# Gate logits from one fp32 product instead of three bf16 parts, and a reordered first choice of an expert

## The chip, the cores and the metric

The kernel runs on one core of a Trainium2 chip. The metric is the device time of one execution in microseconds (us). It took 1074.28 us (median of three runs, 1072.13 to 1075.72).

## The reference

Three stages follow one another. A decayed linear attention over 4 batches, 8 heads, 768 steps and head size 64:

```
for t in range(S):
    state = gamma * state + outer(k[t], v[t])
    y[t] = scale * q[t] @ state
```

Its output, 3072 tokens of 512 values (`x`), goes through a mixture of experts with a fixed capacity. All 3072 x 8 logits are gone through in falling order, and a token goes to the first expert that still has room (384 places each):

```
logits = x @ w_gate                    # 512 x 8
for idx in argsort(-logits.flatten()):
    tok, e = idx // E, idx % E
    if assigned[tok] >= 0 or counts[e] >= cap: continue
    assigned[tok] = e; counts[e] += 1
for e in range(E):
    out[mask_e] = relu(x[mask_e] @ w1[e]) @ w2[e]
```

Last comes a dense layer pair with an ELU between, `elu(x @ w_in) @ w_out`, with 2048 inner values. Since the logits decide an order, they have to be as precise as fp32.

## The kernel before, in words

The work has three stretches.

**Attention with gate (0 to 141 us).** The 3072 tokens are 24 tiles of 128; six tiles form one batch. TensorE (PE) runs a written order, one turn n of a loop for each tile: `transpose_x(n-2)` (four transposes of the finished tile into bank 6), `score(n+1)`, `add_state(n)`, `gate(n-2)` (logits into columns of the same bank 6), `attend(n)`, which is first a product with the state and then one with the masked scores. The last tile of a batch has no `add_state`, the first no product with the state. The result of `attend` lies transposed in bank 4 or 7. The gate takes it from there in three bf16 parts: ScalarE (ACT) rounds it to the high part (`round_high`), VectorE (DVE) subtracts (`take_rest`), ACT rounds the rest (`round_middle`), DVE subtracts again (`take_low`). `gate` then makes 16 small bf16 products with the parts of the gate weights, and DVE adds the two column groups into `lg` (`keep_logits`). `transpose_x(n)` waits for the logits of tile n-1 to be out of bank 6 (`lg_ev`). ACT also copies the fp32 result to `x_T` (`keep_xT`), from which PE transposes, evacuates the transposed tile (`evacuate_x`) and stores it to DRAM. DVE masks the scores (`mask_scores`) and adds up the state (`next_state`); GpSimd (POOL) decays keys, queries and state and splits the dense weights `w_in`. SP issues the loads, three buffers deep.

**First choice of an expert (141 to 187 us).** DVE picks the best expert of each token and builds digit masks of the keys; PE counts; a loop of eight rounds finds the threshold. `finish_a1` to `finish_b2` settle which expert closes first and at which place each token stands. Four one-hot matrices of 128 x 768 elements (`onehots`) and 24 small products (`index_group`) turn this into row indices, `indices` puts them together, and POOL gathers the 384 rows with three indirect DMAs (`gather`). PE meanwhile multiplies dummies (`keep_clock`), then transposes the gathered rows.

**Eight experts in turn (187 us to the end).** Each turn multiplies 384 tokens through w1, w2, w_in and w_out on PE, which is nearly always at work there, while the other engines choose the next expert beside it. This code is not changed.

Each engine runs its instructions in the order in which they are written; semaphores (`wait_ge`, `then_inc`) tie the engines together.

Of the kernel before, what the change touches and what calls it, by code (L numbers as in the profile page):

```python
# [18 lines left out]
BF16 = mybir.dt.bfloat16  # L19
F16 = mybir.dt.float16  # L20
# [6 lines left out]
P = 128  # L27
# [67 lines left out]
def build(nc, dims, qk, kv, w_gate, w1, w2, w_in, w_out, consts, out, cols):  # L95
# [21 lines left out]
    with ExitStack() as ctx:  # L117
# [27 lines left out]
        def sb_early(name, shape, dt=F32):  # L145
# [11 lines left out]
        x_out = [sb_early(f"x_out{r}", [P, DM]) for r in range(2)]  # L157
        x_parts = [[sb_early(f"x_part{r}{z}", [P, KT, P], BF16) for z in "hml"] for r in range(2)]
        x_rest = sb_early("x_rest", [P, DM])[:, :]
        w_gate_hm = sb_early("w_gate_hm", [P, KT, 2 * E], BF16)  # L160
        w_gate_l = sb_early("w_gate_l", [P, KT, E], BF16)
        w_gate_rest = sb_early("w_gate_rest", [P, KT, E])
        w_gate_sb = sb_early("w_gate_sb", [P, KT, E])
# [15 lines left out]

        lg_second = sb("lg_second", [P, E])  # L180
        lg = sb("lg", [P, TILES, E])
# [41 lines left out]
        payload = sb("payload", [P, TILES, TB], F16)  # L223
        onehot = [sb(f"onehot{r}", [P, TPG, P], F16) for r in range(2)]
        idx_f = sb("idx_f", [P, TB])
        idx_next = sb("idx_next", [P, TB], U32)
# [16 lines left out]
            sem("kdec_ok"), sem("qdec_ok"), sem("sdec_ok"), sem("st_done"), sem("state_ok"))  # L243
        av_done, xt_sb, tr_done, x_ev, xt_h, xt_r, xt_m, xt_l, lg_done, lg_ev = (
            sem("av_done"), sem("xt_sb"), sem("tr_done"), sem("x_ev"), sem("xt_h"), sem("xt_r"), sem("xt_m"), sem("xt_l"),
            sem("lg_done"), sem("lg_ev"))
        init_ok = sem("init_ok")
# [136 lines left out]
        def _(pe):  # L384
# [55 lines left out]
            def gate(n):  # L440

                pe.wait_ge(x_ev, n + 1)
                high, middle, low = x_parts[n % 2]
                for part, have in ((high, xt_h), (middle, xt_m)):
                    pe.wait_ge(have, n + 1)
                    for j in range(KT):
                        mm(gate_cols(n, 2 * E), part[:, j, :], w_gate_hm[:, j, :], start=(part is high and j == 0), stop=False)
                for j in range(KT):
                    mm(gate_cols(n, E), high[:, j, :], w_gate_l[:, j, :], start=False, stop=False)
                pe.wait_ge(xt_l, n + 1)  # L450
                for j in range(KT):
                    last = mm(gate_cols(n, E), low[:, j, :], w_gate_hm[:, j, 0:E], start=False, stop=(j == KT - 1))
                last.then_inc(lg_done, 1)
# [14 lines left out]
            for n in range(TILES + 1):  # L468
                if n == 2:
                    pe.wait_ge(c_ld, 16)  # L470
                if n >= 2:
                    transpose_x(n - 2)
                if n < TILES - 1:
                    score(n + 1)
                if n < TILES and goes_on(n):
                    add_state(n)
                if n >= 2:
                    gate(n - 2)
                if n < TILES:
                    attend(n)  # L480
            transpose_x(TILES - 1)
            gate(TILES - 1)

# [36 lines left out]
            def index_group(s, g):  # L520
                pe.wait_ge(payload_ok, s + 1)
                pe.wait_ge(onehot_ok, s * GROUPS + g + 1)
                for t in range(TPG):
                    last = mm(bank[6][:, 64 + g * TB:64 + g * TB + TB], onehot[g % 2][:, t, :], payload[:, g * TPG + t, :],
                              start=(t == 0), stop=(t == TPG - 1))
                last.then_inc(idxp_done, 1)
# [98 lines left out]

            pe.wait_ge(init_ok, 2)
            with pe.Fori(0, DIGITS) as n:
                count(n)
                spread(n)
            totals(0)  # L630
            bases(0)
            for m in range(GROUPS):
                index_group(0, m)
            keep_clock(4)
            for j in range(KT):
# [10 lines left out]
        def _(act):  # L646
            def copy(o, i):
                return nc.scalar.activation(o, i, ACT.Copy)  # L648

            def round_high(n):  # L650

                act.wait_ge(av_done, n + 1)
                wait(act, lg_done, n - 1)
                copy(x_parts[n % 2][0].rearrange("p k t -> p (k t)"), xT_bank(n)[:, :]).then_inc(xt_h, 1)

            def keep_xT(n):

                wait(act, tr_done, n - 1)
                act.wait_ge(xt_r, n + 1)
                copy(x_T[n % 2][:, :], xT_bank(n)[:, :]).then_inc(xt_sb, 1)  # L660

            def round_middle(n):

                copy(x_parts[n % 2][1].rearrange("p k t -> p (k t)"), x_rest).then_inc(xt_m, 1)

# [16 lines left out]
            for n in range(TILES + 1):  # L682
                if n >= 1:
                    round_high(n - 1)
                if n >= 2:
                    evacuate_x(n - 2)
                if n >= 1:
                    keep_xT(n - 1)
                    round_middle(n - 1)
                if n >= 2:  # L690
                    store_x(n - 2)
                if n < TILES and feature_tile(n) is not None:
                    split_w_in(feature_tile(n))
# [72 lines left out]
            split_a(0, 0, 0)  # L766
            split_a(1, 1, 0)
            for j in range(KT):
                evacuate_slot(0, j)
# [9 lines left out]
        def _(dve):  # L779
# [17 lines left out]
            def keep_logits(n):  # L797

                dve.wait_ge(lg_done, n + 1)
                logits = gate_cols(n, 2 * E)  # L800
                link(vec.tensor_copy(lg_second[:, :], logits[:, E:2 * E]))
                vec.scalar_tensor_tensor(out=lg[:, n, :], in0=logits[:, 0:E], scalar=0.0,
                                         in1=lg_second[:, :], op0=ALU.add, op1=ALU.add).then_inc(lg_ev, 1)

            def take_rest(n):

                dve.wait_ge(xt_h, n + 1)
                wait(dve, xt_l, n)
                high = x_parts[n % 2][0].rearrange("p k t -> p (k t)")
                vec.tensor_tensor(x_rest, xT_bank(n)[:, :], high, ALU.subtract).then_inc(xt_r, 1)  # L810

            def take_low(n):

                dve.wait_ge(xt_m, n + 1)
                _, middle, low = [part[:, :, :].rearrange("p k t -> p (k t)") for part in x_parts[n % 2]]
                vec.tensor_tensor(low, x_rest, middle, ALU.subtract).then_inc(xt_l, 1)

# [23 lines left out]
            for n in range(TILES):  # L841
                if n >= 1:
                    take_rest(n - 1)
                if n < TILES - 1:
                    mask_scores(n + 1)
                if n >= 1:
                    take_low(n - 1)
                if goes_on(n):
                    next_state(n)
                if n >= 2:  # L850
                    keep_logits(n - 2)
                if n == 0:
                    dve.wait_ge(gate_ld, 16)

                    w_high, w_middle = w_gate_hm[:, :, 0:E], w_gate_hm[:, :, E:2 * E]
                    link(vec.tensor_copy(w_high, w_gate_sb[:, :, :]))
                    link(vec.tensor_tensor(w_gate_rest[:, :, :], w_gate_sb[:, :, :], w_high, ALU.subtract))
                    link(vec.tensor_copy(w_middle, w_gate_rest[:, :, :]))
                    link(vec.tensor_tensor(w_gate_l[:, :, :], w_gate_rest[:, :, :], w_middle, ALU.subtract))
            dve.wait_ge(c_ld, 16)  # L860
            take_rest(TILES - 1)

            vec.memset(ones_b[:, :], 1.0)
            vec.memset(ones_h[:, :], 1.0)
            vec.memset(free[:, :], 1.0)
            link(vec.tensor_copy(lower_b[:, :], const("lower")))
            vec.memset(zeros[:, :], 0.0).then_inc(init_ok, 1)
# [147 lines left out]
            def onehots(s, g):  # L1015

                if g >= 2:
# [3 lines left out]
                                  ALU.is_equal).then_inc(onehot_ok, 1)  # L1021

            def split_a(i, slot):

                dve.wait_ge(wa_hi, slot * N1 + i + 1)
                vec.tensor_tensor(wa[i % 2][1][:, :, :], w1_raw[:, :, i * P:i * P + P], wa[i % 2][0][:, :, :].bitcast(F32),
                                  ALU.subtract).then_inc(wa_lo, 1)
# [82 lines left out]
            best_experts(most_tiles)  # L1110
            take_low(TILES - 1)
            keep_logits(TILES - 2)
# [26 lines left out]
            for m in range(GROUPS):  # L1139
                onehots(0, m)  # L1140
            close_expert()
            indices(0)
            begin_stage()
            make_keys()
            masks()
            split_a(0, 0)
            split_a(1, 0)
            for j in range(KT):
                split_slot(0, j)
# [132 lines left out]
```

## Time and profile before

| | |
|---|---|
| median of three runs | 1074.28 us |
| the profiled execution, its span | 1074.6 us, 1072.8 us |
| PE at work over the span | 94% |
| DVE, ACT, POOL | 61%, 47%, 37% |
| mean granted TensorE clock | 0.977 of 2.4 GHz |
| attention stretch, first tile loaded to last `attend` | 6.5 to 141.5 us |
| first choice, to the first transpose of gathered rows | 141.5 to 187.0 us |

The shares are means over three stretches with different limits. PE is at 94% because the expert turns fill it; in the attention stretch and above all in the first choice it has gaps. So a change in those two stretches has to be read there, from what PE waits for. In the lists, a row gives the start, the duration, the engine, the line, what is written from what, how many instructions are merged in the row, and in brackets how long the engine had been idle and who ended that. PE rows count two instructions for each fp32 product (`x8` for four of them) and one for each bf16 product or transpose.

### The profile page before, as it was taken

How to read it: one execution, taken by the hardware profiler on the slowest of the kernel's cores; microseconds unless marked ns; L12 is line 12 of the kernel's file. 1: busy time of each engine (PE TensorE's matmuls, PEld its weight loads, DVE VectorE, ACT ScalarE, POOL GpSimd, SP SyncE). 2: the span in 40 equal slices, each digit the busy share in tenths (PEclk: the TensorE clock that was granted, in tenths of full speed). 3: DMA queues.
4: the chain of work that ended last, by engine and by line, in shares of the span. 5: the costliest groups of instructions: out<-in, count | busy, mean ns of one | idle time of the engine just before them, and what ended most of it. 6: DMA issues, size and time to landing. Idle time of an engine off the chain costs nothing. (4 is left out here: it accounts for less than half of the span.)

```text
span 1072.8 us, 19678 instructions
## 1 busy us (share of the span) xinstructions
PE 1004.5 (94%) x6870; PEld 884.4 (82%) x6870; DVE 650.2 (61%) x1622; ACT 506.3 (47%) x1025; POOL 396.5 (37%) x316
## 2 busy tenths in 40 slices
PE   7888843999999999999999999999999999999996
PEld 5667632988988888889888888888888888899995
DVE  5777767557655765577556755675558556752321
ACT  3444420445543555355536552655255635563653
POOL 5666611223432344134423442243324332434233
PEclk9999975999999999999999999999999999999998
DMA  8887833204100410041003100230014000500000
GB/s 311 278 265 254 298 129 108 79 1 158 30 30 0 156 29 29 0 156 29 29 0 124 61 27 2 83 103 6 23 41 145 0 29 2 184 0 31 1 1 30
DMA packets 32757, 87.53 MB, mean 82 GB/s; under 512 B 3280, under 2 KB 3408, under 8 KB 32720
## 3 DMA queue, kind: packets, MB, share of 16 engines
q1 hardware_dynamic: 25424, 68.16, 18.3%
q0 software_dynamic: 3840, 12.59, 3.6%
q10 hardware_dynamic: 3456, 6.29, 1.5%
q8 instruction: 24, 0.39, 0.2%
q14 instruction: 13, 0.11, 0.0%
HBM read 74.44 MB, written 12.58 MB: 81 GB/s over the span
## 5 line engine op out<-in xcount | busy, mean ns | idle before, releaser
L554 PE MATMUL bank<-sb_yTh,sb_w_in_h 128*128 128x384 f32 x512 | 177.0, 346 | 0.0
L556 PE MATMUL bank<-sb_yTh,sb_w_in_l 128*128 128x384 f32 x512 | 172.2, 336 | 0.0
L1223 POOL TENSOR_TENSOR sb_wb0l<-sb_w_out_raw,sb_wb0h 128x512 fp32r<-128x512 f32 x64 | 89.8, 1403 | 222.6 <-ACT sb_wb0h L648 222.6
L555 PE MATMUL bank<-sb_yTl,sb_w_in_h 128*128 128x384 f32 x512 | 171.8, 335 | 0.0
L1223 POOL TENSOR_TENSOR sb_wb1l<-sb_w_out_raw,sb_wb1h 128x512 fp32r<-128x512 f32 x64 | 87.8, 1372 | 144.1 <-ACT sb_wb1h L648 144.0
L1040 DVE SCALAR_TENSOR_TENSOR bank<-bank,sb_h_pos 128x384 f32<-128x384 f32 x128 | 72.2, 564 | 96.1 <-ACT bank L734 93.5
L730 ACT ACTIVATE sb_h_neg<-bank 128x384 f32<-128x384 f32 x128 | 62.7, 490 | 79.3 <-PE bank L556 78.1
L554 PEld LDWEIGHTS bank<-sb_yTh,sb_w_in_h 128*128 128x128 f32 x512 | 96.3, 188 | 3.3
L555 PEld LDWEIGHTS bank<-sb_yTl,sb_w_in_h 128*128 128x128 f32 x512 | 96.3, 188 | 2.4
L556 PEld LDWEIGHTS bank<-sb_yTh,sb_w_in_l 128*128 128x128 f32 x512 | 96.1, 188 | 0.0
L1223 POOL TENSOR_TENSOR sb_wb1l<-sb_w_raw,sb_wb1h 128x512 fp32r<-128x512 f32 x32 | 41.0, 1283 | 105.6 <-ACT sb_wb1h L648 105.6
L1223 POOL TENSOR_TENSOR sb_wb0l<-sb_w_raw,sb_wb0h 128x512 fp32r<-128x512 f32 x32 | 41.2, 1286 | 87.2 <-ACT sb_wb0h L648 87.1
L734 ACT ACTIVATE bank<-sb_h_neg 128x384 f32<-128x384 f32 x128 | 63.5, 496 | 4.0
L731 ACT ACTIVATE sb_h_pos<-bank 128x384 f32<-128x384 f32 x128 | 62.6, 489 | 0.0
L936 DVE TENSOR_REDUCE sb_most<-bank 128x15 f32<-128x120 f32 x56 | 15.7, 280 | 65.5 <-PE bank L508 65.5
L823 DVE TENSOR_TENSOR sb_scores<-bank,sb_tables 128x512 f32<-128x512 f32 x48 | 30.9, 686 | 33.3 <-PE bank L397 33.3
L554 PE MATMUL bank<-sb_xTh,sb_wa0h 128*128 128x384 f32 x128 | 46.0, 360 | 0.0
L554 PE MATMUL bank<-sb_xTh,sb_wa1h 128*128 128x384 f32 x128 | 45.1, 353 | 0.0
L1019 DVE TENSOR_TENSOR sb_onehot<-sb_consts,sb_row_in 128x768 f16<-128x768 f32 x32 | 44.4, 1432 | 0.0
L556 PE MATMUL bank<-sb_xTh,sb_wa0l 128*128 128x384 f32 x128 | 43.6, 340 | 0.0
L555 PE MATMUL bank<-sb_xTl,sb_wa0h 128*128 128x384 f32 x128 | 43.5, 340 | 0.0
L556 PE MATMUL bank<-sb_xTh,sb_wa1l 128*128 128x384 f32 x128 | 43.0, 336 | 0.0
(253 smaller groups left out, 2656.2 us busy)
## 6 DMA issues: line engine op xcount, KB each, us to landing
sb_w_raw<-in_moe_w SPq DMA_DIRECT2D x14, 2048.0 KB, 10.4
sb_qk_in<-in_qk SPq DMA_DIRECT2D x24, 512.0 KB, 6.0
sb_kv_in<-in_kv SPq DMA_DIRECT2D x24, 512.0 KB, 4.1
x_rows<-sb_x_out ACTq DMA_DIRECT2D x24, 256.0 KB, 5.2
sb_w_in_raw<-in_w_in SPq DMA_DIRECT2D x16, 256.0 KB, 4.0
sb_w_out_raw<-in_w_out SPq DMA_DIRECT2D x16, 256.0 KB, 6.5
sb_w_raw<-in_moe_w SPq DMA_DIRECT2D x4, 1024.0 KB, 6.3
sb_tables<-in_consts SPq DMA_DIRECT2D x1, 774.0 KB, 4.9
```

The lines of the kernel that those rows point to most:

```text
L554: mm(o, high[:, j, :], a[0][:, j, :], start=(j == 0), stop=False)
L555: mm(o, high[:, j, :], a[1][:, j, :], start=False, stop=False)
L556: last = mm(o, low[:, j, :], a[0][:, j, :], start=False, stop=(j == KT - 1))
L730: nc.scalar.activation(h_neg[i % 2][:, :], h, ACT.Relu, scale=-1.0).then_inc(neg_ok, 1)
L731: nc.scalar.activation(h_pos[i % 2][:, :], h, ACT.Relu).then_inc(neg_ok, 1)
L734: nc.scalar.activation(h, h_neg[i % 2][:, :], ACT.Exp, scale=-1.0).then_inc(exp_ok, 1)
L823: vec.tensor_tensor(scores[n % 2][:, at], bank[2 * (n % 2) + z][:, :], table("decay")[:, at], ALU.mult).then_inc(masked, 1)
L936: link(vec.tensor_reduce(most[:, :], bank[6][:, SUMS].rearrange("p (e t) -> p t e", e=E), AX, ALU.max))
L1019: vec.tensor_tensor(onehot[g % 2][:, :, :], const("iota").unsqueeze(1).broadcast_to([P, TPG, P]), row_in[:, g * TPG:g * TPG + TPG].unsquee ...
L1040: vec.scalar_tensor_tensor(out=h, in0=h, scalar=1.0, in1=h_pos[i % 2][:, :], op0=ALU.subtract, op1=ALU.add).then_inc(elu_ok, 1)
L1223: gp.tensor_tensor(wb[i % 2][1][:, :], raw, wb[i % 2][0][:, :].bitcast(F32), ALU.subtract).then_inc(wb_lo, 1)
```

## The change

The three bf16 parts go. The gate is one fp32 product from `x_T`, the fp32 copy of the transposed result, with the fp32 gate weights; the logits of a tile leave bank 6 by one copy, which now stands ahead of `next_state`. The last tile's gate stands ahead of its transposes. In the first choice the one-hots compare fp16 with fp16, in a layout in which the six tiles of a group lie innermost; the iota for it is written once into `o_rows`. `indices` stands ahead of `close_expert`, and there are seven dummies instead of four.

```diff
             def gate(n):
-                pe.wait_ge(x_ev, n + 1)
-                high, middle, low = x_parts[n % 2]
-                for part, have in ((high, xt_h), (middle, xt_m)):
-                    pe.wait_ge(have, n + 1)
-                    for j in range(KT):
-                        mm(gate_cols(n, 2 * E), part[:, j, :], w_gate_hm[:, j, :], start=(part is high and j == 0), stop=False)
+                if n < TILES - 1:
+                    pe.wait_ge(x_ev, n + 1)
+                pe.wait_ge(xt_sb, n + 1)
                 for j in range(KT):
-                    mm(gate_cols(n, E), high[:, j, :], w_gate_l[:, j, :], start=False, stop=False)
-                pe.wait_ge(xt_l, n + 1)
-                for j in range(KT):
-                    last = mm(gate_cols(n, E), low[:, j, :], w_gate_hm[:, j, 0:E], start=False, stop=(j == KT - 1))
+                    last = mm(gate_cols(n, E), x_T[n % 2][:, P * j:P * j + P], w_gate_sb[:, j, :], start=(j == 0), stop=(j == KT - 1))
                 last.then_inc(lg_done, 1)
...
+            gate(TILES - 1)
             transpose_x(TILES - 1)
-            gate(TILES - 1)
...
-                    last = mm(bank[6][:, 64 + g * TB:64 + g * TB + TB], onehot[g % 2][:, t, :], payload[:, g * TPG + t, :],
+                    which = onehot_first[g % 2][:, :, t] if first else onehot[g % 2][:, t, :]
+                    last = mm(bank[6][:, 64 + g * TB:64 + g * TB + TB], which, payload[:, g * TPG + t, :],
...
-            keep_clock(4)
+            keep_clock(7)
...
-            def round_high(n):
+            def keep_xT(n):
                 act.wait_ge(av_done, n + 1)
                 wait(act, lg_done, n - 1)
-                copy(x_parts[n % 2][0].rearrange("p k t -> p (k t)"), xT_bank(n)[:, :]).then_inc(xt_h, 1)
-            def keep_xT(n):
-                wait(act, tr_done, n - 1)
-                act.wait_ge(xt_r, n + 1)
                 copy(x_T[n % 2][:, :], xT_bank(n)[:, :]).then_inc(xt_sb, 1)
-            def round_middle(n):
-                copy(x_parts[n % 2][1].rearrange("p k t -> p (k t)"), x_rest).then_inc(xt_m, 1)
...
             def keep_logits(n):
                 dve.wait_ge(lg_done, n + 1)
-                logits = gate_cols(n, 2 * E)
-                link(vec.tensor_copy(lg_second[:, :], logits[:, E:2 * E]))
-                vec.scalar_tensor_tensor(out=lg[:, n, :], in0=logits[:, 0:E], scalar=0.0,
-                                         in1=lg_second[:, :], op0=ALU.add, op1=ALU.add).then_inc(lg_ev, 1)
+                vec.tensor_copy(lg[:, n, :], gate_cols(n, E)).then_inc(lg_ev, 1)
...
             for n in range(TILES):
-                if n >= 1:
-                    take_rest(n - 1)
                 if n < TILES - 1:
                     mask_scores(n + 1)
-                if n >= 1:
-                    take_low(n - 1)
+                if n >= 2:
+                    keep_logits(n - 2)
                 if goes_on(n):
                     next_state(n)
-                if n >= 2:
-                    keep_logits(n - 2)
...
+            vec.tensor_copy(iota_first, const("iota").unsqueeze(2).broadcast_to([P, P, TPG]))
...
+            def onehots_first(g):
+                if g >= 2:
+                    dve.wait_ge(idxp_done, g - 1)
+                if g == 0:
+                    link(vec.tensor_copy(row_h[:, :], row_in[:, :]))
+                vec.tensor_tensor(onehot_first[g % 2], iota_first,
+                                  row_h[:, g * TPG:g * TPG + TPG].unsqueeze(1).broadcast_to([P, P, TPG]),
+                                  ALU.is_equal).then_inc(onehot_ok, 1)
...
             for m in range(GROUPS):
-                onehots(0, m)
+                onehots_first(m)
+            indices(0)
             close_expert()
-            indices(0)
```

Not shown: the buffers of the parts and the splitting of the gate weights go, PE waits for the last `evacuate_x` before it counts, and PE, ACT and DVE get waits on loads and splits that are long done by then.

PE, one full turn of the attention loop (`sb_x_T` is the fp32 copy, `sb_x_part1h`, `m`, `l` the bf16 parts). Before:

```order
L437 MATMUL bank<-sb_consts,sb_x_T 128x128 x4
L397 MATMUL bank<-sb_qk_in 128x128 x8
L409 MATMUL bank<-sb_kv_in,sb_k_dec 64x64 x8
L447 MATMUL bank<-sb_w_gate_hm,sb_x_part1h 128x16 x4
L447 MATMUL bank<-sb_w_gate_hm,sb_x_part1m 128x16 x4
L449 MATMUL bank<-sb_w_gate_l,sb_x_part1h 128x8 x4
L452 MATMUL bank<-sb_w_gate_hm,sb_x_part1l 128x8 x4
L423 MATMUL bank<-sb_q_dec,sb_state 128x128 x4
L427 MATMUL bank<-sb_scores,sb_kv_in 64x128 x8
```

PE, the same turn after the change:

```order
L433 MATMUL bank<-sb_consts,sb_x_T 128x128 x4
L393 MATMUL bank<-sb_qk_in 128x128 x8
L405 MATMUL bank<-sb_kv_in,sb_k_dec 64x64 x8
L442 MATMUL bank<-sb_w_gate_sb,sb_x_T 128x8 x4
L419 MATMUL bank<-sb_q_dec,sb_state 128x128 x4
L423 MATMUL bank<-sb_scores,sb_kv_in 64x128 x8
```

Sixteen bf16 products become four fp32 products in the same place of the turn.

DVE, one full turn of the attention loop. Before:

```order
L810 TENSOR_TENSOR sb_x_rest<-bank,sb_x_part0h 128x512
L823 TENSOR_TENSOR sb_scores<-bank,sb_tables 128x512 x2
L816 TENSOR_TENSOR sb_x_part0l<-sb_x_rest,sb_x_part0m 128x512
L837 TENSOR_TENSOR sb_state<-sb_state_dec,bank 64x4x64 x2
L801 COPY sb_lg_second<-bank 128x8
L802 SCALAR_TENSOR_TENSOR sb_lg<-bank,sb_lg_second 128x8
```

DVE, the same turn after the change:

```order
L788 TENSOR_TENSOR sb_scores<-bank,sb_tables 128x512 x2
L781 COPY sb_lg<-bank 128x8
L802 TENSOR_TENSOR sb_state<-sb_state_dec,bank 64x4x64 x2
```

Two subtractions of 512 elements and one small addition are gone, and the logits leave the bank ahead of the state.

DVE in the first choice, from the last payload column to the first instruction after the indices (`sb_over` starts `close_expert`). Before:

```order
L1007 CAST sb_payload<-sb_pos_t 128x24
L1019 TENSOR_TENSOR sb_onehot<-sb_consts,sb_row_in 128x768 x4
L990 TENSOR_SCALAR sb_over<-sb_pos 128x24
L991 TENSOR_SCALAR sb_taken<-sb_pos 128x24
L992 TENSOR_TENSOR sb_taken<-sb_taken,sb_over 128x24
L993 TENSOR_TENSOR sb_free<-sb_free,sb_taken 128x24
L997 TENSOR_SCALAR sb_ceil_e<-sb_closing 128x8
L998 TENSOR_SCALAR sb_ceil_e<-sb_ceil_e 128x8
L999 TENSOR_TENSOR sb_lg<-sb_lg,sb_ceil_e 128x192
L1011 TENSOR_REDUCE sb_idx_f<-bank 128x3
L1012 TENSOR_SCALAR sb_idx_next<-sb_idx_f 128x3
```

DVE, the same place after the change:

```order
L960 CAST sb_payload<-sb_pos_t 128x24
L981 CAST sb_row_h<-sb_row_in 128x24
L982 TENSOR_TENSOR sb_onehot<-sb_o_rows,sb_row_h 128x768 x4
L964 TENSOR_REDUCE sb_idx_f<-bank 128x3
L965 TENSOR_SCALAR sb_idx_next<-sb_idx_f 128x3
L943 TENSOR_SCALAR sb_over<-sb_pos 128x24
```

One small cast is added ahead of the one-hots, and the seven instructions of `close_expert` moved from ahead of the indices to behind them.

## Rows read from the trace of the kernel before

**Rows 1.** Stretches: us, then busy us of each engine, PE clock, DMA share, GB/s

```profile
80.00:100.00 20.00, 16.65 (x265) 14.22 (x264) 14.60 (x26) 9.27 (x18) 13.55 (x12) 1.00 0.83 268
120.00:140.00 20.00, 15.96 (x254) 13.66 (x252) 14.04 (x26) 9.37 (x18) 12.69 (x11) 1.00 0.93 337
```

**Rows 2.** Waits from 17 to 142 us: waiter, releaser, us in total, times, longest

```profile
PE bank L437 <- DVE sb_lg L802: 22.2, 21, 1.2
...
PE bank L409 <- issue: 1.1, 1, 1.1
```

**Rows 3.** PE in order of time, one full turn of the attention loop

```profile
113.74 0.63 PE L437 MATMUL bank<-sb_consts,sb_x_T 128*128 128x128 f32 x4 [1.10 <-DVE sb_lg L802]
...
116.00 0.26 PE L447 MATMUL bank<-sb_w_gate_hm,sb_x_part1h 128*128 128x16 bf16 x4
...
116.42 1.14 PE L423 MATMUL bank<-sb_q_dec,sb_state 128*128 128x128 f32 x8
117.49 1.09 PE L427 MATMUL bank<-sb_scores,sb_kv_in 128*64 128x128 f32 x16
119.72 0.52 PE L437 MATMUL bank<-sb_consts,sb_x_T 128*128 128x128 f32 x3 [1.14 <-DVE sb_lg L802]
```

**Rows 4.** DVE in order of time, the same turn

```profile
116.69 1.72 DVE L816 TENSOR_TENSOR sb_x_part0l<-sb_x_rest,sb_x_part0m 128x512 bf16<-128x512 f32 x1
...
119.41 0.17 DVE L802 SCALAR_TENSOR_TENSOR sb_lg<-bank,sb_lg_second 128x8 f32<-128x8 f32 x1
```

**Rows 5.** Lines L423 and L447: duration of one, ns min/median/max, first and last start

```profile
L423 PEld LDWEIGHTS bank<-sb_q_dec,sb_state x160: 186/192/192, 15.0 to 140.1; 128*128 128x128 f32 x160
L423 PE MATMUL bank<-sb_q_dec,sb_state x160: 275/275/377, 15.0 to 140.2; 128*128 128x128 f32 x160
...
L447 PEld LDWEIGHTS bank<-sb_w_gate_hm,sb_x_part0h x48: 95/96/99, 20.6 to 142.8; 128*128 128x128 bf16 x48
```

**Rows 6.** PE in order of time, from the last attend to the second half count

```profile
141.42 0.66 PE L437 MATMUL bank<-sb_consts,sb_x_T 128*128 128x128 f32 x4
142.77 0.26 PE L447 MATMUL bank<-sb_w_gate_hm,sb_x_part0h 128*128 128x16 bf16 x4 [0.69 <-ACT sb_x_out L648]
...
151.22 0.46 PE L489 MATMUL bank<-sb_mask,sb_stand 128*8 128x15 bf16 x12 [2.49 <-DVE sb_mask L900]
```

**Rows 7.** DVE in order of time, the same stretch

```profile
145.75 0.33 DVE L880 TENSOR_TENSOR sb_pick<-sb_pick 128x176 f32<-128x176 f32 x1
...
148.38 0.17 DVE L801 COPY sb_lg_second<-bank 128x8 f32<-128x8 f32 x1 [0.29 <-PE bank L452]
```

**Rows 8.** All engines in order of time, one-hots to the gathered rows

```profile
174.23 3.56 DVE L1019 TENSOR_TENSOR sb_onehot<-sb_consts,sb_row_in 128x768 f16<-128x768 f32 x4
...
177.94 0.30 PE L524 MATMUL bank<-sb_payload,sb_onehot 128*128 128x3 f16 x6 [0.57 <-DVE sb_onehot L1019]
...
178.09 5.57 PE L463 MATMUL bank<-sb_consts 128*128 128x448 f32 x8
...
179.44 0.17 DVE L1012 TENSOR_SCALAR sb_idx_next<-sb_idx_f 128x3 uint32<-128x3 f32 x1
...
187.03 2.82 PE L535 MATMUL bank<-sb_consts,sb_xg 128*128 128x128 f32 x12 [3.37 <-DMA sb_xg<-x_rows,sb_idx_next]
```

**Rows 9.** Line L1049, 193 to 215 us: duration of one, ns min/median/max

```profile
L1049 DVE SCALAR_TENSOR_TENSOR sb_hid0l<-bank,sb_hid0h x2: 551/554/557, 194.0 to 204.7; 128x384 fp32r<-128x384 f32 x2
```

**Rows 10.** Stretches around the dummies and the gathered rows, columns as in rows 1

```profile
183.00:184.00 1.00, 0.66 (x2) 0.00 (x0) 0.97 (x3) 0.00 (x0) 0.70 (x1) 1.00 0.77 209
...
192.50:193.00 0.50, 0.50 (x3) 0.50 (x3) 0.00 (x0) 0.00 (x0) 0.00 (x0) 0.50 1.04 397
193.00:194.00 1.00, 1.00 (x8) 1.00 (x7) 0.00 (x1) 0.53 (x2) 0.00 (x0) 1.00 1.06 391
```

**Rows 11.** PE in order of time, second hidden block and the count after it

```profile
193.27 0.34 PE L554 MATMUL bank<-sb_xTh,sb_wa1h 128*128 128x384 f32 x1
...
195.47 0.35 PE L502 MATMUL bank<-sb_mask,sb_stand 128*32 128x60 bf16 x6
```

More of the change, by code:

```diff
@@ L157, in build @@
         x_out = [sb_early(f"x_out{r}", [P, DM]) for r in range(2)]
[L158 to L162, printed above, removed]
         w_gate_sb = sb_early("w_gate_sb", [P, KT, E])
@@ L178, in build @@
         h_pos = [sb(f"h_pos{r}", [P, CAP]) for r in range(2)]
-        lg_second = sb("lg_second", [P, E])
         lg = sb("lg", [P, TILES, E])
@@ L224, in build @@
         onehot = [sb(f"onehot{r}", [P, TPG, P], F16) for r in range(2)]
+        onehot_first = [o[:, :, :].rearrange("p t q -> p (t q)").rearrange("p (q t) -> p q t", t=TPG) for o in onehot]
+        iota_first = o_rows[:, 0, 0:P * TPG // 2].bitcast(F16).rearrange("p (q t) -> p q t", t=TPG)
+        row_h = sb("row_h", [P, TILES], F16)
         idx_f = sb("idx_f", [P, TB])
@@ L243, in build @@
             sem("kdec_ok"), sem("qdec_ok"), sem("sdec_ok"), sem("st_done"), sem("state_ok"))
-        av_done, xt_sb, tr_done, x_ev, xt_h, xt_r, xt_m, xt_l, lg_done, lg_ev = (
-            sem("av_done"), sem("xt_sb"), sem("tr_done"), sem("x_ev"), sem("xt_h"), sem("xt_r"), sem("xt_m"), sem("xt_l"),
-            sem("lg_done"), sem("lg_ev"))
+        av_done, xt_sb, tr_done, x_ev, lg_done, lg_ev = (
+            sem("av_done"), sem("xt_sb"), sem("tr_done"), sem("x_ev"), sem("lg_done"), sem("lg_ev"))
         init_ok = sem("init_ok")
@@ L470, in _ @@
                     pe.wait_ge(c_ld, 16)
+                    pe.wait_ge(gate_ld, 16)
                 if n >= 2:
@@ L522, in index_group @@
                 pe.wait_ge(onehot_ok, s * GROUPS + g + 1)
+                first = isinstance(s, int) and s == 0
                 for t in range(TPG):
-                    last = mm(bank[6][:, 64 + g * TB:64 + g * TB + TB], onehot[g % 2][:, t, :], payload[:, g * TPG + t, :],
+                    which = onehot_first[g % 2][:, :, t] if first else onehot[g % 2][:, t, :]
+                    last = mm(bank[6][:, 64 + g * TB:64 + g * TB + TB], which, payload[:, g * TPG + t, :],
                               start=(t == 0), stop=(t == TPG - 1))
@@ L626, in _ @@
             pe.wait_ge(init_ok, 2)
+            pe.wait_ge(x_ev, TILES)
             with pe.Fori(0, DIGITS) as n:
@@ L683, in _ @@
                 if n >= 1:
-                    round_high(n - 1)
+                    keep_xT(n - 1)
                 if n >= 2:
                     evacuate_x(n - 2)
-                if n >= 1:
-                    keep_xT(n - 1)
-                    round_middle(n - 1)
-                if n >= 2:
                     store_x(n - 2)
@@ L767, in _ @@
             split_a(1, 1, 0)
+            act.wait_ge(win_lo, N2)
             for j in range(KT):
@@ L799, in keep_logits @@
                 dve.wait_ge(lg_done, n + 1)
-                logits = gate_cols(n, 2 * E)
-                link(vec.tensor_copy(lg_second[:, :], logits[:, E:2 * E]))
-                vec.scalar_tensor_tensor(out=lg[:, n, :], in0=logits[:, 0:E], scalar=0.0,
-                                         in1=lg_second[:, :], op0=ALU.add, op1=ALU.add).then_inc(lg_ev, 1)
[L805 to L816, printed above, removed]
+                vec.tensor_copy(lg[:, n, :], gate_cols(n, E)).then_inc(lg_ev, 1)
             def mask_scores(n):
@@ L841, in _ @@
             for n in range(TILES):
-                if n >= 1:
-                    take_rest(n - 1)
                 if n < TILES - 1:
                     mask_scores(n + 1)
-                if n >= 1:
-                    take_low(n - 1)
+                if n >= 2:
+                    keep_logits(n - 2)
                 if goes_on(n):
                     next_state(n)
-                if n >= 2:
-                    keep_logits(n - 2)
[L852 to L859, printed above, removed]
             dve.wait_ge(c_ld, 16)
-            take_rest(TILES - 1)
             vec.memset(ones_b[:, :], 1.0)
@@ L1110, in _ @@
             best_experts(most_tiles)
-            take_low(TILES - 1)
             keep_logits(TILES - 2)
@@ L1147, in _ @@
             split_a(1, 0)
+            dve.wait_ge(win_lo, N2)
             for j in range(KT):
```

## Prediction

> **What bounds the kernel now.** I read the stretches first, then the waits of the attention stretch, then the instructions in order of time at the places of the edit. The expert turns (from 187 us on) hold PE all but full and their code stays, so only what lies before them, and how they start, can move.
>
> In the attention stretch PE is busy 16 to 17 of 20 us, and the DMA engines at a share of 0.83 for 268 GB/s [rows 1]. The waits name the hole: the transposes of L437 stand 21 times, 22.2 us in all, until DVE has written `lg` in L802 [rows 2]. One turn shows how. PE starts its transposes at 113.74, has its gate at 116.00, the product with the state at 116.42, the one with the scores at 117.49, and would be ready at about 118.6. It starts the next turn at 119.72, 1.14 us later [rows 3]. DVE was late because `take_low`, 1.72 us long, and then `next_state` stood ahead of the logits, which it writes only at 119.41 although the gate ended near 116.5 [rows 4]. So a turn is 5.98 us, 4.84 of PE work and 1.14 of waiting on a DVE queue.
>
> After the last tile, PE is at the mercy of DVE until the one-hots, and then of the gather [rows 6 to 8].
>
> **The change, part by part.** The sum is made against the profiled execution, 1074.6 us, which is 0.3 above the median of the runs.
>
> *A. The wait on the logits.* After the change, DVE copies the logits as soon as the gate is done and the masks are out. From the gate's end to the next transposes lie the two products, 2.2 us [rows 3], and the copy is an instruction of 0.17, so the wait is gone: -22.2. `next_state` now stands behind the copy. The next to need the state is the product with the state one turn later, some 4.3 us behind it, so that is covered. What is late next is PE itself: no other wait of PE in this stretch came to more than 1.1 [rows 2]. The gate still waits for `evacuate_x`, but that copy now has one ACT copy of 0.6 us ahead of it, and the scores and `add_state` lie between (2.26 us from transposes to gate, rows 3), which hides it.
>
> *The price of the fp32 gate.* Four fp32 products are eight weight loads and eight passes. The trace of before shows no fp32 product with so few columns. The same weights (128 x 128 fp32) with 128 columns make up L423, four products in 1.07 us (116.42 to 117.49, rows 3), and fewer columns can't take longer: upper bound 1.07, unless loads and passes stop overlapping (a rival). From below, the sixteen bf16 products take 0.42 (116.00 to 116.42), half as many instructions would take 0.21. A weight load lasts 192 ns in fp32 and 96 in bf16 [rows 5], so I am near the upper end and take 0.97, 0.55 more than now. Gates of 22 tiles stand ahead of the last `attend`: +12.1.
>
> The Trainium skill ("TensorE: Matmul & The Clock Gate", section "LDWEIGHTS (loading the stationary operand)") gives a load of 128 columns as 128 / 1.2 ns, and its section on fast weight load says that this mode does not serve fp32. That speaks against the change in kind, as the two durations of rows 5 do. As an estimate from its figure eight loads are 0.85 us, and the sum below would be 2.8 us lower.
>
> *The start.* `add_state` of tile 2 stood 1.1 us [rows 2], because POOL's decay of the keys was queued behind a split of `w_in` whose rounded half ACT delivered behind three copies of the gate's parts. Two of these go: -1.1. (If POOL is held by its loads instead, 0.)
>
> A is -22.2 + 12.1 - 1.1 = -11.2.
>
> *B. After the last `attend`.* Counted from the transposes at 141.42, the second half of the first count starts at 151.22, 9.80 later [rows 6]. After the change the gate of tile 22 still starts 1.35 in (142.77, rows 6) and ends, with the drain, at about 2.4. Copy and link bring DVE to `stands` at 2.65. From `stands` (145.75) to the count there are 5.47 us in the trace; 0.29 of them waited for the last gate [rows 7], which now follows the one before and is done by 3.5; one instruction less is another 0.2. That gives 2.65 + 4.98 = 7.63, a gain of 2.2. The new iota copy of 768 elements (0.89 us, a quarter of L1019's 3.56 in rows 8) falls before the gate of tile 22 ends, when DVE waits anyway; without that cover it costs its 0.9.
>
> *C. The indices.* Before: 174.23 (first one-hot) to 179.61 (indices written), 5.38 us, of which the one-hots take 3.56 [rows 8]. After: the cast 0.2, four one-hots, 0.45 for the last group on PE (one-hots end 177.79, products 178.24), then 0.06 and the two instructions of `indices`, 0.38. The 1.4 us of `close_expert` fall behind and are covered by the gather, which lands 7.4 us after the indices. The cost of an fp16 one-hot isn't in the trace. It lies between 0.17, what the smallest instruction takes, and 0.89, no gain. If two elements go per step it is as an instruction of 384 elements, 0.55 long in L1049 [rows 9], about 0.05 less when back to back as in L1019. I take 0.50, since operand sizes halve. Sum 0.2 + 2.0 + 0.45 + 0.44 = 3.09: -2.3. With 0.89 it is -0.7.
>
> *D. The dummies and the clock.* Before, four dummies (178.09, 5.57 us, rows 8) brought the clock to full by 183 us, but PE then stood until 187.03, and the clock is at 0.50 until 192.5 and full only from 193 [rows 10]. So all transposes and the first hidden block ran at half clock; from 187.03 to the count at 195.47 it is 8.44 us [rows 8, 11]. After the change the gather lands 7.9 us after the last index product. Seven dummies are 7 x 1.4 = 9.8 at half clock; if the clock rises as it did before, under 5 us in, the rest takes half, 7.3 in all. PE then stands under 1 us and the clock stays full. With a later rise the dummies run up to half a us into the gathered rows; I allow 0.1. At full clock the first piece comes through ACT and DVE at about 1.1, three more splits of 0.55 (L1049) end near 2.8 to 3.3, the last three products take 0.5, the second block 2.2 (193.27 to 195.47, at full clock): 6.0 against 8.44, so -2.4, and with the dummies -2.3. Bounds: 0 (the clock falls as before) and -2.9 (half of the 5.8 us at half clock).
>
> **The sum:** 11.2 + 2.2 + 2.3 + 2.3 = 18.0 us; 1074.6 - 18.0 = 1056.6 us.
>
> **The rivals.**
>
> *The weight loads don't overlap.* If each of the eight loads takes its full 192 ns before the next begins, the gate is 1.52: +24.2 instead of +12.1, and 0.55 lost again in B, so 1069.3. Against it: eight such loads and passes fit in 1.07 us in L423.
>
> *Slower than before.* The same place, one step further: load and pass of each of the eight follow one another, 192 + 275 ns [rows 5], a gate of 3.7 us. Then A is 22.2 + 1.1 - 22 x 3.3 = +50 and B loses 2.8 and becomes +0.6: about 1121 us. It decides from the point where a gate costs more than 1.7 us (30.1 us of savings over 23 gates is 1.3 above 0.42). For it: the accumulation over four products into one small column group, with nothing between to hide it. Against it: the bf16 gates accumulate alike and show no such steps.
>
> *The loads become the bound.* About 1.5 MB go per tile; at 5.1 us a turn that is 292 GB/s, more than the 268 of now, at a share of some 0.9. If the DMA engines gave no more than 268, the scores would wait for `qk_in` and A would be lost but for the start: 1066.7. Against it: 337 GB/s between 120 and 140 us [rows 1].
>
> *The gate is cheaper than I take it.* At 0.42, as now, A is -23.3 and B -2.7: 1044. A turn would then want about 330 GB/s, which is at the edge of what rows 1 show.
>
> *Strided one-hots.* PE now takes its weights for an index group every sixth element. If each of the six loads then takes 192 ns instead of about 50 [rows 8, 5], the four groups (1.15 us each) outlast the one-hots, and C is 0.2 + 0.5 + 4.6 + 0.5 = 5.8 against 5.38: 1059.3 instead of 1056.6. The Trainium skill ("SBUF — State Buffer", section "Specifications (TRN2)") says that an access which crosses to a new 16-byte line pays a penalty, and steps of 12 bytes would cross nearly each time. No row of before reads weights with a step.
>
> *The change does nothing:* the wait on L802 stays because DVE is held elsewhere. DVE loses about 3 us of work in each turn, so I give that no chance of its own.
>
> **How the numbers follow.** My case 0.66, with a range of its own from 1052 to 1061 (gate 0.85 to 1.07, one-hots 0.5 to 0.89, clock). Strided one-hots 0.10 (1059, inside it). Loads without overlap 0.07 (1069), DMA 0.05 (1067), cheaper gate 0.10 (1044 to 1052), slower 0.02 (1121). For 8 in 10 I reach halfway into the cheaper gate and up to the DMA case: 1049 to 1066. A measurement of this kernel can tell 0.3%, 3.2 us. All cases but the slower one lie over 3.2 us below 1074.3; with a remainder for mixtures: faster 0.95, same 0.03, slower 0.02.
>
> **What will show it.** Right: no wait of the transposes on `lg`, PE without gaps in a turn of about 5.4 us, a gate of 0.85 to 1.07 from its first product to the next line, the last `attend` ending near 130 us; one-hots of 0.5, indices about 3.1 after the first cast, the clock full when the gathered rows are transposed. Wrong: a gate of over 1.2 us or under 0.6, PE waiting for `qk_in`, POOL's decays or `state` in the turns, index groups longer than the one-hots, or the clock at half at the first hidden block.

## The result and the profile after

The changed kernel takes 1065.53 us (median of 4, 1064.65 to 1066.35) against 1073.91 before (4 runs): a ratio of 0.9922, interval 0.9902 to 0.9942. The profiled execution took 1064.73 us with a span of 1062.9. It is faster, clear of the noise, but by 8.4 us (9.9 between the profiled executions) where 18.0 were forecast.

In the attention stretch all went as forecast. Stretches, columns as in [rows 1]:

```profile
80.00:100.00 20.00, 20.00 (x253) 17.54 (x254) 7.39 (x18) 5.96 (x10) 13.67 (x13) 1.00 0.88 288
100.00:120.00 20.00, 20.00 (x264) 17.50 (x262) 8.61 (x21) 6.14 (x11) 14.15 (x13) 1.00 0.93 315
```

By these rows PE has no idle time left. The two waits of [rows 2] are gone. From 17 to 128 us PE's list holds one line, a wait of the gate that stood in the list before too, at 0.7 us:

```profile
PE bank L442 <- ACT sb_x_out L642: 0.7, 1, 0.7
```

PE over one turn, in order of time, answering to [rows 3]:

```profile
102.21 0.66 PE L433 MATMUL bank<-sb_consts,sb_x_T 128*128 128x128 f32 x4
...
104.51 1.06 PE L442 MATMUL bank<-sb_w_gate_sb,sb_x_T 128*128 128x8 f32 x8
...
105.42 1.14 PE L419 MATMUL bank<-sb_q_dec,sb_state 128*128 128x128 f32 x8
...
106.49 1.09 PE L423 MATMUL bank<-sb_scores,sb_kv_in 128*64 128x128 f32 x16
...
107.52 0.33 PE L433 MATMUL bank<-sb_consts,sb_x_T 128*128 128x128 f32 x1
```

A turn is 5.31 us (102.21 to 107.52) and was 5.98; the gate, from its start to the next line's, takes 0.91 (104.51 to 105.42). The tail and the first choice, PE and DVE in order of time, answering to [rows 6] and [rows 8]:

```profile
127.77 0.66 PE L433 MATMUL bank<-sb_consts,sb_x_T 128*128 128x128 f32 x4
...
135.23 0.46 PE L480 MATMUL bank<-sb_mask,sb_stand 128*8 128x15 bf16 x12 [2.26 <-DVE sb_mask L853]
...
158.25 0.17 DVE L981 CAST sb_row_h<-sb_row_in 128x24 f16<-128x24 f32 x1
158.45 2.19 DVE L982 TENSOR_TENSOR sb_onehot<-sb_o_rows,sb_row_h 128x768 f16<-128x768 f16 x4
...
160.31 0.88 PE L517 MATMUL bank<-sb_payload,sb_onehot 128*128 128x3 f16 x12 [0.27 <-DVE sb_onehot L982]
...
161.06 7.85 PE L453 MATMUL bank<-sb_consts 128*128 128x448 f32 x14
...
161.44 0.17 DVE L965 TENSOR_SCALAR sb_idx_next<-sb_idx_f 128x3 uint32<-128x3 f32 x1
...
169.15 1.53 PE L528 MATMUL bank<-sb_consts,sb_xg 128*128 128x128 f32 x12 [0.25 <-DMA sb_xg<-x_rows,sb_idx_next]
...
175.46 0.34 PE L493 MATMUL bank<-sb_mask,sb_stand 128*32 128x60 bf16 x6
```

The last row is the first count of the expert turns; before it stood at 195.47 [rows 11]. So 20.0 us are saved by then. From there to the end of the span it was 1072.8 - 195.47 = 877.3 us and is 1062.9 - 175.46 = 887.4: 10.1 us are lost again, in turns whose text nobody edited. The waits from 240 to 930 us show where. First come two of DVE, then one of PE (waiter, releaser, us in total, times, longest):

```profile
DVE sb_own L878 <- issue: 14.3, 6, 2.6
...
DVE sb_own L878 <- PE bank L493: 12.2, 24, 0.8
```

```profile
PE bank L499 <- DVE sb_tally_e L882: 8.4, 6, 1.6
```

Before, DVE's `sb_own` had the second kind alone, 30 times, and PE's product with `sb_tally_e` did not wait. The six times are the six jumps back of DVE's loop over the experts, whose body runs seven times. One of them, DVE and PE in order of time:

```profile
286.01 0.69 DVE L1060 COPY sb_o_rows<-bank 128x512 f32<-128x512 f32 x1 [0.35 <-PE bank L573]
...
289.05 0.21 DVE L878 TENSOR_TENSOR sb_own<-bank,sb_consts 32x60 f32<-32x60 f32 x1 [2.35 <-issue]
...
289.57 0.27 DVE L882 TENSOR_TENSOR sb_tally_e<-bank,sb_consts 32x120 f16<-32x120 f32 x1
289.90 0.22 PE L499 MATMUL bank<-sb_tally_e,sb_ones_h 32*128 32x120 f16 x1 [1.38 <-DVE sb_tally_e L882]
```

The copy ends the body of the loop (286.01 + 0.69), `sb_own` begins it, and between them DVE stands 2.35 us with nothing to wait for ("issue"): the count it reads was done at 286.24. In the kernel before, the same two follow each other at once:

```profile
306.00 0.69 DVE L1097 COPY sb_o_rows<-bank 128x512 f32<-128x512 f32 x1 [0.35 <-PE bank L580]
...
306.61 0.20 DVE L925 TENSOR_TENSOR sb_own<-bank,sb_consts 32x60 f32<-32x60 f32 x1
```

The profile also lists the DMA queues that bring instructions. One of them, q14, moves in step with DVE's loop. From 240 to 930 us, the kernel before and then the changed one (packets, MB, share of the engines):

```profile
q14 instruction: 2, 0.02, 0.0%
```

```profile
q14 instruction: 31, 0.25, 0.1%
```

Five packets come in each pass. After the branch at 286.09 they start at 287.11 (DVE's next instruction, the loop's first, runs at 288.92), 289.55, 301.78, 341.04 and 387.82, that is when DVE is at 0, 5, 53, 182 and 302 of the 317 instructions of the body; the other passes have the same places within 2. A packet is 8 KB, which is 128 instructions at the 64 bytes that one takes in the built program; that fits the last three places, which are 129 and 120 apart. The change took 98 instructions out ahead of this loop (DVE's trace has 316 up to it, before 414; as built the loop starts at 273 and started at 371).

**Theory.** Code comes in pieces of 128 instructions, and four of them are held for DVE. At its new place the loop touches four, and the fifth, fetched ahead, pushes out the first, so that each jump back waits for it. From the places of the packets (the second piece is asked for at about 53) the loop starts some 75 to 77 into a piece. Its 317 instructions fit into three pieces only if it starts between 0 and 67. Before the change it started 98 further, at about 47 of the next piece. **Rivals:** the data or the waits of the changed kernel hold DVE there, wherever its code lies; or the pieces are 256 instructions and two are held.

The second rival goes by the Trainium skill ("Runtime: NRT & Kernel Launch", section "Instruction fetch mechanics"): blocks of 16 KiB, two of them, and a taken branch to a block outside forces a fetch before work goes on.

### The profile page after: what moved, and what is told of

It is laid out like the page before. It is cut to its first block and busy times, and to the rows that moved or that the text cites. A ratio compares the mean times of both kernels' runs of the same rounds, so it can differ in the third digit from the quotient of the medians.

```text
span 1062.9 us, 19139 instructions
## 1 busy us (share of the span) xinstructions
PE 1016.4 (96%) x6684; PEld 894.9 (84%) x6684; DVE 597.0 (56%) x1548; ACT 482.5 (45%) x977; POOL 388.4 (37%) x316
## 5 line engine op out<-in xcount | busy, mean ns | idle before, releaser
L642 ACT ACTIVATE sb_x_T<-bank 128x512 f32<-128x512 f32 x24 | 14.4, 598 | 83.4 <-PE bank L423 83.4
L642 ACT ACTIVATE sb_wb0h<-sb_w_raw 128x512 fp32r<-128x512 f32 x32 | 20.2, 632 | 55.0 <-PE bank L563 47.5
```

## The experiments

**1. The loop moved.** 64 small memsets stand where DVE idles for its first load; they only push the loop 64 instructions further:

```
             vec.memset(zeros[:, :], 0.0).then_inc(init_ok, 1)
+            for k in range(64):
+                vec.memset(lg[:, k // E, k % E:k % E + 1], 0.0)
             dve.wait_ge(tables_ld, 16)
```

> The changed kernel with 64 one-column memsets more at the head of VectorE's program, where it idles 5.6 us (2.10 to 7.70) for the tables' load. Nothing else differs, but the expert loop stands 64 instructions further on. Theory (the loop lies across one 128-instruction piece too many at its new place, so each of its 6 jumps back waits for code to be fetched): the idle time ahead of sb_own goes from 14.3 us to under 1, the instruction queue q14 moves 6 packets in the expert turns and not 36, and the 10.1 us come back: 1055.4 us (1053.5 to 1057). Rival (something in the data or the waits of the changed kernel holds VectorE at the loop's head, wherever the code stands): 1065.5 us, 14.3 us idle as before.

Measured: 1055.39 us (1055.03 to 1055.91), ratio 0.9824, interval 0.9808 to 0.9841. From 240 to 930 us `sb_own` has one line of waits, and q14 is as before the change:

```profile
DVE sb_own L880 <- PE bank L493: 12.6, 30, 0.8
```

```profile
q14 instruction: 2, 0.02, 0.0%
```

Sixty-four more instructions make the kernel 10 us faster. From the first count of the expert turns to the end of the span it is 877.3 us again, as before the change. No other version that does all the work was faster; experiments 5 and 6 are level with it.

**2. The stall put into the kernel before**, with the same loop of 30 memsets and nothing of the change:

> The kernel before with 30 one-column memsets more at the head of VectorE's program, nothing else. Counted in the built programs its expert loop then stands at the same offset in a piece of 128 instructions as the changed kernel's (both 17 past a multiple of 128, plus what the loader puts ahead). Theory with pieces of 128 instructions (8 KB, the packet size of q14) of which four are held: the stall comes into a kernel that has none of the change: +10 us, 1084 us (1082 to 1086), VectorE idle about 2.4 us at each of 6 jumps, 5 packets a turn on q14. Rival that holds the change itself responsible: 1073.9. Rival with two pieces of 256 instructions: the loop would still fit in two, 1073.9.

Measured: 1085.44 us (1083.95 to 1085.81), ratio 1.0100, interval 1.0083 to 1.0117. The rows of the changed kernel stand in it, their totals to the tenth:

```profile
DVE sb_own L927 <- issue: 14.3, 6, 2.5
```

```profile
PE bank L508 <- DVE sb_tally_e L931: 8.4, 6, 1.5
```

```profile
q14 instruction: 32, 0.26, 0.1%
```

Its packets start at instruction 53, 180 and 302 of the body, the places of the changed kernel. From the first count to the end it takes 887.4 us, as the changed kernel does; the other 1.1 us of its loss lie ahead of that count. So neither the gate nor the one-hots cause the stall.

**3. Nearly one piece further**, 65 memsets at the head and 3 in each of 19 turns:

```
                 if goes_on(n):
                     next_state(n)
+                if 1 <= n <= 19:
+                    for k in range(3):
+                        vec.memset(lg[:, n, k:k + 1], 0.0)
```

> The changed kernel with 122 one-column memsets more, 65 at the head of VectorE's program and 3 in each of 19 attention turns, where VectorE idles over 1.5 us a turn. Theory of 128-instruction pieces: 122 is nearly one piece, the loop stands at 71 in its piece (with a loader's share of about 60 read from when packets come), 317 instructions from there reach into a fourth piece, and the stall is back: 1065.5 us (1064 to 1068), 30 packets or more on q14 in the turns. Theory of 256-instruction pieces: 122 is half a piece, the loop fits in two pieces: 1055.4. Rival that the place does not matter: 1065.5 as well, but it also says 1065.5 for 64 memsets.

Measured: 1064.15 us (2 runs), and the stall is back:

```profile
DVE sb_own L883 <- issue: 14.2, 6, 2.5
```

Against the changed kernel 64 more instructions cure it and 122 do not, and in experiment 2 the loop stands 98 + 30 = 128 further and has the same packets at the same places. So it repeats, with a period near 128. The changed kernel stalls as it is; with pieces of 256 in two places this one and experiment 2, about half such a piece further, would then have been free of it. The rule of the Trainium skill holds here in kind (a jump to code that is not held waits, some 2.4 us of DVE each), not in size: these runs show packets of 8 KB and a period near 128. That four pieces are held, and that one is fetched ahead, is worked out from the five packets a pass and from these three kernels. The edges that this forecasts, at about 51 and 118 more instructions, were not run.

**4. The gate alone.** The first choice as before, with 66 memsets that put the loop where it fits:

```
-            keep_clock(7)
+            keep_clock(4)
...
-                onehots_first(m)
-            indices(0)
+                onehots(0, m)
             close_expert()
+            indices(0)
```

Not shown: the memsets, the products that read the one-hots in their old order again, and the iota copy, which goes.

> The changed kernel with its first-choice part undone: one-hots of the first choice as before (fp32 in, rows in order), the indices after the next expert's preparation, 4 dummies; 66 memsets at the head of VectorE's program put the loop where it fits. So the plain fp32 gate alone, against the kernel before. Theory: the first-choice parts are worth the 2.0 (C) and 2.1 us (D) that the comparison of the traces shows, so 1055.4 + 4.1 = 1059.5 us (1058 to 1061), and the gate alone -14.4 (13.65 and .8 of the start). Rival: an earlier gate alone lets the weight loads come in earlier and the first-choice parts are worth less, below 1058; or they hang together (the longer dummies only pay with the early indices), above 1061.

Measured: 1059.50 us (1058.44 to 1059.91), ratio 0.9860, interval 0.9844 to 0.9877. So the gate is worth 14.7 us (1074.16 for the kernel before, run beside it, less 1059.50), and the first choice 4.1 (1059.50 less 1055.39).

**5. Four dummies and not seven**, all else as in experiment 1:

> The changed kernel, loop put where it fits (64 memsets), with 4 dummies and not 7: part D undone alone. Theory (the three more dummies keep the clock up across the gather, 2.1 us from the transposes to the first count): 1057.5 us (1056.8 to 1058.3), the granted clock at half in the first transposes, 8.2 to 8.5 us from them to the count and not 6.3. Rival (the clock would have stayed up anyway, since the gather now lands earlier behind the dummies): 1055.4.

Measured: 1055.46 us (1054.80 to 1056.73), no difference: the rival is right. In the profiled execution PE stands for 3.18 us, but the clock stays. PE in order of time, then the stretch ahead of the gathered rows:

```profile
161.66 4.92 PE L453 MATMUL bank<-sb_consts 128*128 128x448 f32 x8
...
169.76 1.53 PE L528 MATMUL bank<-sb_consts,sb_xg 128*128 128x128 f32 x12 [3.18 <-DMA sb_xg<-x_rows,sb_idx_next]
```

```profile
169.00:169.50 0.50, 0.00 (x0) 0.00 (x0) 0.00 (x0) 0.00 (x0) 0.00 (x0) 1.00 0.04 16
```

**6. `close_expert` ahead of the indices again:**

```
-            indices(0)
             close_expert()
+            indices(0)
```

> The changed kernel, loop put where it fits, with close_expert ahead of the indices again (its 8 instructions, 1.5 us; 0.6 of it beside the last index group on PE). Theory: the indices come 0.9 us later, the gather too, and the dummies still reach near it: 1056.3 us (1055.7 to 1057.2). Rival (the gather is bound by its own issue or by the queue, not by when the indices are there): 1055.4. A third way: the gap behind the dummies grows to 1.2 us and the clock falls, 1057 to 1058.5.

Measured: 1055.96 us (1055.57 to 1056.65), ratio 0.9832, interval 0.9816 to 0.9849: 0.6 above experiment 1, too near to be told from it by the times. The rows tell them apart. The last instruction of the indices starts at 162.68, 3.83 after the first one-hot's start, and in experiment 1 2.99 after it: 0.84 later, as expected. The transposes of the gathered rows start 11.51 after the first one-hot and not 10.48, and the first count 17.81 and not 16.70. So the gather follows the indices, and their early place is worth about 1.1 us in the profile. The rival is wrong, and so is the third way: PE stands for 1.57 us, and the clock stays full.

**7. Every gate twice**, the second overwriting the first:

```
-                for j in range(KT):
+                for j in 2 * list(range(KT)):
                     last = mm(gate_cols(n, E), x_T[n % 2]...
```

> The changed kernel, loop put where it fits, every gate computed twice (the second overwrites the first): 8 more loads and passes a tile. Theory (PE is the bound of the attention turn, and 0.90 us is all that a gate costs): 23 gates on the path, +20.7 us: 1076 us (1074 to 1078), a turn of 6.2 us. Rival (the loads or another engine bound the turn at 5.3, and the gate lies partly in their shadow): under 1070.

Measured: 1077.47 us (1075.68 to 1080.81), 22.1 above experiment 1. A turn takes 6.19 us and not 5.30, so a gate costs 0.89 and all of it is on the path: 18.8 over the first 21 turns. The rest lies behind them, where the last three gates are doubled too and the clock is at 0.50 from 146.5 to 149.5 us.

**8. A quarter of every gate:** `for j in (0,)`, with start and stop on it. It leaves out three of the four products, so its logits are not the right ones; it serves to measure the turn.

> The changed kernel, loop put where it fits, with the first of the gate's four products alone (logits from a quarter of the features, so other rows are routed; the counts of rows and steps stay). Theory (PE alone bounds the turn): a gate of about 0.25, a turn of 4.65 us, 23 x 0.65 less: 1040.5 us (1039 to 1043). Rival (the loads, at a share of 0.84 to 0.91 now, end the gain near a turn of 4.9): 1046 to 1049, with waits of the scores for qk_in or of the stores.

Measured: 1040.59 us (1039.76 to 1041.43). The turn is 4.63, 0.67 less for three quarters of a gate. The loads still keep up. The stretch from 80 to 100 us:

```profile
80.00:100.00 20.00, 19.76 (x267) 16.95 (x267) 9.77 (x23) 7.41 (x13) 14.33 (x13) 1.00 0.96 334
```

From 17 to 112 us PE waits once for `qk_in`, for 0.2 us. So PE alone bounds the turn of the changed kernel. At a share of 0.96 the loads would follow closely behind.

**9 and 10. More on the dummies.** Seven dummies beside the late indices of experiment 4, and three beside the early ones of experiment 1.

> The fp32 gate alone (first choice as before) with 7 dummies: part D done without part C. With 4 dummies PE stood 3.49 us and the clock was at half from 171.0; 7 end about 1 us ahead of the gather. Theory (in D it is the length of PE's standing that decides, and the dummies fill it): the clock stays full, 2.1 us less than with 4: 1057.4 us (1056.7 to 1058.2), the transposes 1.5 long and not 2.8. Rival (the clock falls for another reason than the standing, since 4 dummies changed nothing with early indices): 1059.5 as with 4.

> The changed kernel, loop put where it fits, with 3 dummies: PE stands about 4 us ahead of the gathered rows, against 3.18 us with 4 dummies (clock full) and 0 with 7. Theory (4 dummies were just enough with the early indices, and the reserve ends there): the clock falls before the transposes, 8.3 us from them to the count: 1057.5 us (1056.8 to 1058.4). Rival (with the early indices the dummies are no longer needed): 1055.4.

Measured: 1056.83 (1056.65 to 1056.98, ratio 0.9844) and 1056.92 us (1056.78 to 1057.07, ratio 0.9845). The times differ by little, so the profiles (one execution of each) are compared from the first one-hot's start to the first count, in us:

| kernel | indices | dummies | PE stands | clock when rows come | one-hot to count |
|---|---|---|---|---|---|
| experiment 4 | late | 4 | 3.49 | half | 20.95 |
| experiment 9 | late | 7 | 0.72 | full | 19.09 |
| experiment 10 | early | 3 | 3.08 | full, half from about 170.8 | 17.77 |
| experiment 5 | early | 4 | 3.18 | full | 16.97 |
| experiment 1 | early | 7 | 0 | full | 16.70 |

With late indices the three dummies give 1.86 us, as the theory had it. With early ones they give 0.27. Three are too few, though PE stood no longer than with four; the fall came while PE already transposed (stretches of experiment 10):

```profile
170.00:171.00 1.00, 0.55 (x4) 0.55 (x5) 0.00 (x0) 0.00 (x0) 0.00 (x0) 0.90 0.00 0
171.00:172.00 1.00, 1.00 (x7) 1.00 (x6) 0.24 (x1) 0.75 (x2) 0.00 (x0) 0.50 0.28 33
```

So the length of PE's standing does not decide alone. In experiment 10 the clock had become full only at about 167.4, as the dummies ended, in 4 at 167.6, 1.1 us ahead of their end (it fell at 171.0, 1.2 ahead of the rows), and in 5 at 165.0, 1.5 us ahead. Nor do the dummies alone set when it rises: it rose 3.4 us after the first dummy's start in 5, 4.8 in 10 and 5.1 in experiment 1. What decides beside the standing stays open, and with it how safe four dummies are in other executions than the four measured.

## Why the prediction was wrong, step by step

**The step that failed** is its first: "The expert turns (from 187 us on) hold PE all but full and their code stays, so only what lies before them, and how they start, can move." Their code stayed as text, and moved as a place in DVE's program: each of six jumps back waited some 2.4 us on DVE for code. That cost 10.1 us in the profiles from the first count on; in times it is 10.1 by experiment 1 and 11.3 by experiment 2. The sum put it at nothing, and no rival held it. Without it the forecast of 1056.6 would have met 1055.4. That 1065.53 still lies within the stated 1049 to 1066 is luck: the upper end was drawn for loads that become the bound, which did not happen.

**A, the wait on the logits: right, somewhat low.** The last transposes after an `attend` went from 141.42 [rows 6] to 127.77: -13.65, forecast -11.2. The wait on the logits and the 1.1 of the start went as forecast. The gate was taken at 0.97 and is 0.91 in the turn shown (0.89 by experiment 7). From first product to next line the 22 gates take 20.3 us, before 9.5: +10.9 for a forecast of +12.1, which is 1.2 of the 2.45. Most of the rest is in the products beside them: those with the scores take 1.45 less in all, now that PE goes straight on, and the transposes 0.6 more. The estimate of 0.85 for eight loads, from the Trainium skill ("TensorE: Matmul & The Clock Gate", section "LDWEIGHTS (loading the stationary operand)"), is 0.04 to 0.06 low, the 0.97 taken is 0.06 to 0.08 high.

**B, the tail: right.** 127.77 to 135.23 is 7.46 against 9.80 [rows 6], -2.34 for -2.2.

**C, the indices: right.** 158.25 (cast) to 161.61 is 3.36 against 5.38 [rows 8], -2.0 for -2.3. A one-hot takes 0.55 (2.19 for four) where 0.50 was taken, which is most of the difference. The rival of strided weights is small: twelve products take 0.88, 0.44 a group where it was 0.30 [rows 8], and they hide behind the one-hots except for the last.

**D, the dummies and the clock: right in size, half wrong in cause.** 169.15 to 175.46 is 6.31 against 8.44 [rows 8, 11], -2.13 for -2.3. The prediction gave this to the seven dummies. Experiment 5 shows that four did as well in the times, and within 0.3 us in the profile, once the indices are early; the three more are reserve there, and worth 1.9 only with late indices.

**The rivals.** Loads without overlap (1.52) and the slower case (3.7) fall with the gate of 0.91. "The loads become the bound" falls with experiment 8: they deliver 334 GB/s when PE asks. "The gate is cheaper" (0.42) falls by the same row as the first two.

Sum up to the first count: 13.65 + 2.34 + 2.0 + 2.13, less 0.12 for a gather 0.12 longer, is 20.0 for a forecast of 18.0. Less 10.1 it is 9.9, the difference of the profiled executions (1074.6 - 1064.7).

## What to carry to other kernels

When an edit shortens or lengthens the program of an engine that runs a loop later on, count that engine's instructions ahead of the loop, before and after: the loop moves against the pieces in which code is fetched, and a body that no longer fits pays at every jump back. In a profile this is an idle "issue" in front of the first instruction of a loop, once a pass, together with packets on the instruction queue in step with it. Try a few cheap instructions in an idle stretch ahead of the loop before you judge a change by its time: here 64 of them gave 10.1 us, and the change without them 8.4.

## What the runs showed of the hardware

- Between the branch and the next instruction of DVE lay 2.83 us (286.09 to 288.92) when a packet on q14 came in between; the packet started 1.0 after the branch. 1.7 us of each reached the end (10.1 over six passes), 1.4 of it as PE's wait for `sb_tally_e`; for the rest PE had other work.
- An fp32 product of 128 x 128 weights and 8 columns costs 0.22 us in a row of four (0.89 for a gate in experiment 7, 0.67 for three products in experiment 8), although the trace gives a weight load of this size 192 ns [rows 5] and there are two to a product.
- With PE standing for 3.18 us after its dummies the clock stayed full (experiment 5). With 3.49 it fell, 2.3 us after the dummies' end (experiment 4); with 3.08 after three dummies it fell too, 0.3 us after PE was at work again (experiment 10). Each is one profiled execution.
